# A float32 attention and feed-forward kernel: seven products for eight in all four large matrix products, run in stages over all tokens with operands through DRAM

**Trace summary.** One profiled execution on the slowest core, in us unless ns is written; L12 is line 12 of the kernel. 1 busy time (PEld: TensorE's weight loads), 2 busy tenths in 40 slices (PEclk: granted clock), 3 DMA queues, 4 the chain that ended last, 5 costly groups with the idle time before them and its releaser, 6 DMA issues.

```text
span 903.3 us, 15642 instructions
## 1 busy us (share of the span) xinstructions
PE 888.2 (98%) x6068; PEld 790.6 (88%) x6068; DVE 580.8 (64%) x732; ACT 408.7 (45%) x675; POOL 220.2 (24%) x223
## 2 busy tenths in 40 slices
PE   8999999999799999999999999999999999999998
PEld 7878888787689999999999998889888988988897
DVE  5655555555576676666656688777787676666652
ACT  4544454445434344334433473444444444634333
POOL 0100000002452326232543215331161313113100
PEclk9999999999999999999999999999999999999999
DMA  7444534534331114111421243121314122141201
GB/s 233 138 134 128 163 93 141 158 106 159 94 121 62 37 52 180 48 47 48 161 73 48 70 152 128 62 79 48 140 71 155 55 65 75 48 149 61 70 24 70
DMA packets 62023, 89.19 MB, mean 99 GB/s; under 512 B 29840, under 2 KB 40464, under 8 KB 61200
## 3 DMA queue, kind: packets, MB, share of 16 engines
q1 hardware_dynamic: 61968, 88.45, 30.0%
HBM read 74.13 MB, written 14.30 MB: 98 GB/s over the span
## 4 chain that ended last, share of the span: by engine, by line
PE 49%; DVE 1%; ACT 0%; issue 0%; DVEq 0%; ACTq 0%
PE banks L884 24%; PE banks L935 22%; PE banks L913 3%; DVE wc L205 0%; DVE pg L1112 0%; DVE wprod_lo L1126 0%; DVE c L1138 0%; ACT wc L199 0%; DVE c L1103 0%; ACT stage L1023 0%; DVEq L1102 0%; ACTq L982 0%
## 5 line engine op out<-in xcount | busy, mean ns | idle before, releaser
L884 PE MATMUL banks<-xc,wc 128*128 128x384 f32 x2016 | 404.0, 337 | 5.6 <-ACT s L983 4.3
L884 PEld LDWEIGHTS banks<-xc,wc 128*128 128x128 f32 x2016 | 351.6, 188 | 31.1 <-DVE xc L258 4.7
L983 ACT COPY s<-banks 128x384 f32<-128x384 f32 x144 | 69.3, 481 | 250.2 <-PE banks L884 250.1
L174 POOL TENSOR_TENSOR w_raw<-w_raw 128x256 f32<-128x256 f32 x48 | 37.4, 780 | 450.3 <-DMA w_raw<-in_w_units 450.3
L1103 DVE TENSOR_TENSOR c<-s,banks 128x384 f32<-128x384 f32 x144 | 79.4, 552 | 103.2 <-PE banks L884 64.5
L205 DVE TENSOR_TENSOR wc<-w_raw,wc 128x1024 fp32r<-128x1024 f32 x96 | 116.1, 1217 | 18.0 <-ACT wc L199 17.8
L1112 DVE TENSOR_TENSOR pg<-c,pg 128x384 fp32r<-128x384 f32 x120 | 91.9, 770 | 53.7 <-ACT pg L990 53.3
L935 PE MATMUL banks<-wprod_hi,pg 128*128 128x512 f32 x432 | 113.2, 393 | 0.0
L935 PE MATMUL banks<-wprod_lo,pg 128*128 128x512 f32 x432 | 112.4, 393 | 0.0
L913 PE MATMUL banks<-pg,wprod_hi 128*128 128x256 f32 (+1 forms) x384 | 104.3, 338 | 1.9 <-DVE pg L1112 1.8
L990 ACT CAST pg<-c 128x384 fp32r<-128x384 f32 x120 | 61.8, 515 | 87.2 <-DVE c L1132 48.0
(11 more groups left out here) (67 smaller groups left out, 958.8 us busy)
## 6 DMA issues: line engine op xcount, KB each, us to landing
w_raw<-in_w_units SPq DMA_DIRECT2D x48, 384.0 KB, 3.6
wo_raw<-in_w_out SPq DMA_DIRECT2D x24, 512.0 KB, 3.5
w_raw<-in_w_units SPq DMA_DIRECT2D x48, 128.0 KB, 3.9
k_raw<-in_kT SPq DMA_DIRECT2D x16, 320.0 KB, 3.5
q_raw<-in_qT SPq DMA_DIRECT2D x16, 320.0 KB, 4.0
stage<-r_dram SPq DMA_DIRECT2D x32, 144.0 KB, 3.0
x_raw_dram<-stage SPq DMA_DIRECT2D x16, 288.0 KB, 3.3
x_raw<-x_raw_dram SPq DMA_DIRECT2D x3, 1536.0 KB, 6.6
```

What stands on the lines that cost most here:

```text
L884: last = pe.matmul(bank, ff.wc[u % 2][:, w, i, k * P:(k + 1) * P], x[:, a, k, :], start=(i in (P1, P2, P5) and t == 0 and k == 0), stop=(t ...
L983: act.copy(out[:, :], y_bank).then_inc(copied, 1)
```

**Old kernel.**

| what | value |
|---|---|
| time, median of 3 runs | 902.63 us (901.0 to 904.88) |
| span of the profiled execution | 903.3 us |
| PE busy | 888.2 us, 98% |
| DVE, ACT, POOL busy | 580.8 us, 408.7 us, 220.2 us |
| matmuls of L884, 128x384 | 2016 |
| matmuls of L913, half 128x512 and half 128x256 | 576 |
| matmuls of L935, 128x512 | 864 |
| DMA, mean over the span | 99 GB/s, 89.19 MB |

**Task.**

```python
def _attn_ref(q, k, v, w_phi):              # q, k, v: 4 x 8 x 576 x 64; w_phi: 64 x 128
    def phi(x):
        proj = np.einsum('bhsd,df->bhsf', x, w_phi)
        proj = proj - np.max(np.abs(proj), axis=-1, keepdims=True)
        return np.concatenate([np.exp(proj), np.exp(-proj)], axis=-1)
    q_p, k_p = (phi(q), phi(k))
    kv = np.einsum('bhsf,bhsd->bhfd', k_p, v)
    z = np.sum(k_p, axis=2)
    num = np.einsum('bhsf,bhfd->bhsd', q_p, kv)
    den = np.einsum('bhsf,bhf->bhs', q_p, z)[..., None] + 1e-06
    return (num / den).astype(np.float32)

def _moe_ref(x, w1, w2, w3, w_out):         # x: 2304 x 512, w1, w2: 512 x 1024, w3: 1024 x 1024, w_out: 1024 x 512
    a = x @ w1
    b = x @ w2
    h = a * b @ w3
    return (h @ w_out).astype(np.float32)

def _moe2_ref(x, w_in, w_out):              # w_in: 512 x 2048, w_out: 2048 x 512
    h = x @ w_in
    r = np.maximum(h, 0.0)
    g = r * r
    return (g @ w_out).astype(np.float32)
```

**Change tried.** The second product of each layer is now also done with seven products for eight, so each layer's work is cut into stages over all 2304 tokens: GATE (12 steps), MIX (3 steps), EXPAND (12 steps) and OUT (9 groups). A step computes two groups of the 2 by 2 blocks, with two PSUM banks each out of eight. GpSimd forms the sums of blocks that the next stage needs, and the blocks and the sums, seven tiles for four, are stored to DRAM as float32 and loaded again by the next stage, into rings of 4 (MIX) and 6 (OUT) slots, where ScalarE and VectorE split them. The block sums of the last weight are formed during MIX and also pass through DRAM. All transfers are issued by one queue in the order of the program. In attention, the first weights and tokens of GATE are split earlier, and the product of w3 and w_out is kept as float32 and split at the end of GATE. Most of SBUF is placed by hand.

```diff
+UNIT_PAIRS = 4
+GATE, MIX, EXPAND, OUT = range(4)
+GATE_STEPS = UNIT_PAIRS * SUPERS
+MIX_STEPS = SUPERS
+EXPAND_STEPS = UNIT_PAIRS * SUPERS
+MIX_FIRST = GATE_STEPS
+EXPAND_FIRST = MIX_FIRST + MIX_STEPS
+STEPS = EXPAND_FIRST + EXPAND_STEPS
...
+RING_W, RING_G1, RING_G2 = 10, 4, 6
...
+def stage_of(t):
+    return GATE if t < MIX_FIRST else (MIX if t < EXPAND_FIRST else EXPAND)
...
-                w, a = TERMS[t]
-                last = pe.matmul(acc[b][:, cols], wprod[w][:, j * D_MODEL + n * P:j * D_MODEL + (n + 1) * P],
-                                 pg[u % 2][:, a, 0, tokens], start=(j == 0 and t == 0 and (wide or d == 0)),
-                                 stop=(j == UNITS - 1 and t == 2), skip_group_check=True)
...
-                last = pe.matmul(acc[c], pg[u % 2][:, a, f, c * P:(c + 1) * P],
-                                 wo[u % 2][:, w, f * D_MODEL:(f + 1) * D_MODEL],
-                                 start=(j == 0 and m == 0), stop=(j == UNITS - 1 and m == 5), skip_group_check=True)
...
-            for u in range(1, NU):
-                for i in range(COMBOS):
-                    product(u, i)
-                    fill(u, i)
...
+            def product(t, i, g):
+                q, s = 2 * t + g, t % SUPERS
+                if g == 0:
+                    operands_made(t, i)
+                bank_free(q, i)
+                bank = z_bank(q) if i in (P2, P5, P3) else y_bank(q)
+                st = stage_of(t)
+                inner = UNIT_PAIRS if st == MIX else 2
+                for m, (a, b) in enumerate(TERMS):
+                    for k in range(inner):
+                        if st == GATE:
+                            w, x = w1.half(a, t // SUPERS, i)[:, g, k * P:(k + 1) * P], x1.half(b, s, i)[:, k, :]
+                        elif st == MIX:
+                            w, x = wp.half(a, 0, i)[:, k, g * P:(g + 1) * P], g1.half(b, s, i)[:, k, :]
+                        else:
+                            n = (t - EXPAND_FIRST) // SUPERS
+                            w, x = w2.half(a, n, i)[:, g, k * P:(k + 1) * P], x2.half(b, s, i)[:, k, :]
+                        done = pe.matmul(bank, w, x, start=(i in (P1, P2, P5) and m == 0 and k == 0),
+                                         stop=(m == 2 and k == inner - 1), skip_group_check=True)
+                done.then_inc(prod_done, 1)
+            def out_product(q, i):
+                k = q - OUT_FIRST
+                if k == 0:
+                    pe.wait_ge(wo.lo_made, i + 1)
+                pe.wait_ge(g2.lo_made, COMBOS * k + i + 1)
+                bank_free(q, i)
+                bank = z_bank(q) if i in (P2, P5, P3) else y_bank(q)
+                for m, (a, b) in enumerate(TERMS):
+                    for f in range(KF2 // 2):
+                        done = pe.matmul(bank, g2.half(a, k, i)[:, f, :], wo.half(b, 0, i)[:, f, :],
+                                         start=(i in (P1, P2, P5) and m == 0 and f == 0),
+                                         stop=(m == 2 and f == KF2 // 2 - 1), skip_group_check=True)
+                done.then_inc(prod_done, 1)
...
+            for t in range(1, STEPS):
                 for i in range(COMBOS):
+                    for g in range(2):
+                        product(t, i, g)
+            for q in range(OUT_FIRST, OUT_FIRST + OUT_GROUPS):
+                for i in range(COMBOS):
+                    out_product(q, i)
...
+            def expand_sums(t):
+                q = 2 * t
+                a, b = ex_first[t % 2], ex_second[t % 2]
+                a11, a12, a21, a22 = a[0][:, :, :], a[1][:, :, :], b[0][:, :, :], b[1][:, :, :]
+                s2, s1, s4 = (x[:, :, :] for x in ex_sum)
+                made = sums_before(t)
+                pool.wait_ge(stored[(t - 1) % 2], stored_through(t - 1))
+                group_out(pool, q + 1)
+                pool.tensor_tensor(s1, a21, a22, ALU.add).then_inc(sums_made, 1)
+                pool.wait_ge(sums_made, made + 1)
+                pool.tensor_tensor(s2, s1, a11, ALU.subtract).then_inc(sums_made, 1)
+                pool.wait_ge(sums_made, made + 2)
+                pool.tensor_tensor(s4, a12, s2, ALU.subtract).then_inc(sums_made, 1)
+                pool.tensor_tensor(a21, a11, a21, ALU.subtract).then_inc(sums_made, 1)
...
+            def store_step(t):
+                s = t % SUPERS
+                e = stored[t % 2]
+                made = sums_before(t)
+                if stage_of(t) == GATE:
+                    n = t // SUPERS
...
+                elif stage_of(t) == EXPAND:
+                    n = (t - EXPAND_FIRST) // SUPERS
+                    rows = slice(2 * n, 2 * n + 2)
+                    a, b = ex_first[t % 2], ex_second[t % 2]
+                    sp.wait_ge(out_done, out_count(2 * t + 1))
+                    for i, tile in ((P1, a[0]), (P2, a[1]), (P4, b[1])):
+                        sp.dma_start(g2_dram[s, i, :, rows, :], tile[:, :, :]).then_inc(e, 16)
+                    for k, (i, tile) in enumerate(((P5, ex_sum[1]), (P6, ex_sum[0]), (P3, ex_sum[2]), (P7, b[0]))):
+                        sp.wait_ge(sums_made, made + k + 1)
+                        sp.dma_start(g2_dram[s, i, :, rows, :], tile[:, :, :]).then_inc(e, 16)
...
+            def load_g1(p):
+                s, i = divmod(p, COMBOS)
+                slot = p % RING_G1
+                sp.dma_start(g1.raw[slot][:, :, :], g1_dram[s, i]).then_inc(g1.loaded[slot], 16)
+            def load_y(s):
+                for i in range(COMBOS):
+                    sp.dma_start(x2.raw[x2.slot(s, i)][:, :, :], y_dram[s, i]).then_inc(x2.loaded[s], 16)
+            def load_g2(p):
+                k, i = divmod(p, COMBOS)
+                s, tile = divmod(k, TOKEN_TILES)
+                slot = p % RING_G2
+                sp.dma_start(g2.raw[slot][:, :, :], g2_dram[s, i, :, :, tile * P:(tile + 1) * P])\
+                  .then_inc(g2.loaded[slot], 16)
...
+            def store_wos(r):
+                rows = slice(4 * r, 4 * r + 4)
+                for k, i in enumerate((P5, P6, P4, P7)):
+                    sp.wait_ge(wos_made, 4 * r + k + 1)
+                    sp.dma_start(wo_sum_dram[{P6: 0, P5: 1, P4: 2, P7: 3}[i], :, rows, :], wos[i][:, :, :])\
+                      .then_inc(wos_stored, 16)
+                sp.wait_ge(wos_stored, 64 * (r + 1))
+            def landed(t):
+                sp.wait_ge(stored[t % 2], stored_through(t))
...
+            for t in range(MIX_FIRST, EXPAND_FIRST):
+                s = t - MIX_FIRST
+                if s == 0:
+                    freed(t - 1, P3)
+                    load_g1(3)
+                    load_wos(0)
+                    load_w_top(sp, w2, 0, w2_dram[0])
+                    load_a21(sp, w2, 0, w2_dram[0])
+                    load_a22(sp, w2, 0, w2_dram[0])
+                if s == 2:
+                    sp.wait_ge(wp.lo_made, COMBOS)
+                    landed(t - 2)
+                    load_y(0)
+                for i in range(COMBOS):
+                    p = COMBOS * s + i + RING_G1
+                    if p < COMBOS * SUPERS:
+                        freed(t, i)
+                        if p == COMBOS:
+                            landed(t - 2)
+                        elif p == 2 * COMBOS:
+                            landed(t - 2)
+                        load_g1(p)
+                    if s == 0 and i == P4:
+                        store_wos(0)
+                        load_wos(1)
+                    if s > 0 and i < 2:
+                        store_mix(t - 1, i)
+                    if s == 1 and i == P4:
+                        store_wos(1)
+                    if s == 2 and i == P7:
+                        landed(t - 1)
+                        load_y(1)
...
+                if t == STEPS - 2:
+                    freed(t - 1, P3)
+                    for i in (P1, P2, P6):
+                        load_wo(i)
+                if t == STEPS - 1:
+                    load_wo(P5)
+                    load_wo(P7)
+                    freed(t - 1, P3)
+                    landed(t - 2)
+                    landed(t - 3)
+                    for p in range(3):
+                        load_g2(p)
+                store_step(t)
+            freed(STEPS - 1, P3)
+            load_wo(P4)
+            load_g2(3)
+            load_wo(P3)
+            load_g2(4)
+            load_g2(5)
...
+        def wo_hi(act, i):
+            act.wait_ge(wo.loaded[i], 16)
+            if i >= P5:
+                act.wait_ge(prod_done, products_before(STEPS - 1, P3, 1))
+            elif i >= P2:
+                act.wait_ge(prod_done, products_before(STEPS - 2, P3, 1))
+            make_hi(act, wo, 0, i)
```

More of the change, by code:

```diff
@@ new lines, with __init__, half, slot @@
+class Operand:
+    def __init__(self, at, sem, name, shape, places):
+        self.hi, self.lo, self.raw = [], [], []
+        for i, (hi, lo) in enumerate(places):
+            self.hi.append(at(f"{name}_hi{i}", [P, *shape], hi, F32R))
```

(274 more changed lines are left out.)

1094 lines of the change are left out of this document (594 added, 500 removed).

**Forecast.** The prediction took TensorE to bound the feed-forward part: 902.6 us less 33 us of matmuls plus 24 us of stalls gives about 894 us, between 874 and 922, with chances 0.54 faster, 0.17 same, 0.29 slower.

**After the run.** New time over old: 1.117, so slower.

The kernel after takes 1008.08 us (median of 4 runs, 1004.52 to 1010.51) beside 901.82 us before: a ratio of 1.117 with a 95% interval of 1.114 to 1.121. It is 106 us slower where 894 us was predicted.

The account below looks back on a forecast made before the run.

Parts of the forecast that it names:

- The arithmetic: Second products, gated and squared layers: matmuls go from 101 to 87 us and 200 to 181 us, about 33 us less.
- what comes back at the seams: Stalls at OUT's start, in MIX, and at GATE, EXPAND and the first tokens: 24 us added, nothing left to fill gaps.
- 12 us at the start of OUT: OUT's start: late weight blocks and operands, some 6 MB landing in about 17 us and split, against seven 2.9 us products.
- 7 us in MIX: MIX: about 33 MB in one queue that also waits for GpSimd, 92 us at 360 GB/s against 87 us: 7 us.
- 5 us for EXPAND, GATE and the first tokens: Weight changes in GATE and EXPAND, where a sum waits for its load, and the first tokens: 5 us of stall.
- its mechanism: OUT's start: sync queue waits for four last block sums, about 1.9 us each, before issuing two weight blocks and next operands.
- the rival named in the prediction: DMA bounds MIX and OUT: at 238 GB/s MIX takes 139 us, not 87, total about 939 us; chance of slower 0.29.

**Why the prediction was wrong.**

The four stages are GATE and MIX, the first and the second product of the gated layer, and EXPAND and OUT, those of the squared layer.

**The arithmetic was right.** The prediction took about 33 us off TensorE's matmuls: fewer for the second products, at 0.12 us for 256 columns and 0.173 us for 384. With the reloads of operands and the block sums taken away and all matmuls kept, the kernel takes 898.3 us, and 25.6 us of that is still waiting. MIX then takes 87.4 us, as computed. So the rest would come to about 873 us, an estimate from these two numbers, where the saving alone would have given 902.6 - 33, about 870 us.

**The step that failed is the size of what comes back at the seams.** A seam is a place where TensorE has to wait for the next operands or weights. The prediction said that nothing is left to fill a gap, and named the late issue of loads behind GpSimd's sums, but counted 12 us at the start of OUT, 7 us in MIX and 5 us for EXPAND, GATE and the first tokens, 24 us in all. Measured are 139 us for MIX against 87 us needed, 230 against 175 us for EXPAND and 222 against 181 us for OUT: about 148 us. The prediction priced a seam as one transfer time or one late sum. It did not follow an operand from the slot that comes free, through the queue, the landing, two splits and the product, and did not look for what stands ahead of it at each place. At the start of OUT its mechanism is a part of it: the queue waits for the last four block sums, which take 11.0 us where four at 1.9 us were counted. But two waits of 11.1 and 14.0 us stand there, 25 us in place of 12. With the sums formed and not stored they are 6.0 and 9.3 us, and without sums of the tokens still 11.2 and 8.6 us, so most of them does not come from the sums. In the second wait ScalarE, which has to empty a PSUM bank for TensorE, is itself held up for 20.94 us by the load of a later operand.

**The main cause is waiting for operands that are now reloaded inside the stages.** TensorE stands idle for about 105 us after GATE. With the operands of MIX, the later weights of EXPAND and four of the last weights not reloaded, the time falls from 1008 to 933 us, 75 of the 106 us lost; with these loads went their splits and, in EXPAND, the sums of those weights. In the kernel before, TensorE had two kinds of work to alternate; after, each product of MIX and OUT needs the next operand of a ring of four or six. No run put the alternation back, so that it would cover these waits is argued and not shown.

**In MIX it is the order in one queue more than the bytes.** With 17 operand loads issued from ScalarE's queue as soon as their slots are free, together with the late weight loads of EXPAND, MIX takes 110 us instead of 139 and the kernel 979 us, and TensorE's waits there for the remainders of the operands fall from 21.9 to 1.7 us. The bytes are the smaller part: with 58 MB less traffic MIX takes 120 us and the kernel 988 us, and these waits stay at 22.3 us. The moved loads also have a DMA queue of their own, which no run separates from the order of issue. So the rival named in the prediction, DMA bounding MIX at 139 us, gave the right length of MIX for the wrong reason: the DMA share in MIX was 0.72 at 259 GB/s, and rose to 0.86 at 314 GB/s when the queue was relieved. There is little room behind that: 0.86 of 110 us is about 95 us of transfers, an estimate, beside 87 us of matmuls. Within MIX the block sums of the last weight weigh nearly as much as the order: without them it takes 114 us and the kernel 987 us, though 8.4 MB of traffic go with them, so that the wait and the bytes are not told apart.

**In EXPAND it is the sums and the weights.** Without the block sums of the tokens the kernel takes 970 us and EXPAND 206 us. With the sums formed but not stored it takes 987 us and EXPAND 226 us, so about 18 us come with GpSimd's work itself, and TensorE's waits for VectorE go with it while those for the weights stay at 15 us: VectorE's square of 128x384 takes 1048 ns in the mean beside it and 556 ns without. The section "SBUF: two separate sides" of the page "SBUF — State Buffer" of the Trainium skill says that a VectorE instruction with two inputs in SBUF and a GpSimd instruction that reads SBUF lock each other out for a whole instruction. The traces agree: the square has its tile in SBUF as both inputs and takes 1.62 and 1.77 us when GpSimd adds, while the additions with an input in PSUM stay at 0.54 to 0.56 us:

```profile
745.24 0.56 DVE L1542 TENSOR_TENSOR ex_first<-ex_first,banks 128x384 f32<-128x384 f32 x1 [1.94 <-PE banks L1306]
745.83 1.77 DVE L1581 SCALAR_TENSOR_TENSOR ex_first<-ex_first 128x384 f32<-128x384 f32 x1
747.52 0.54 DVE L1542 TENSOR_TENSOR ex_first<-ex_first,banks 128x384 f32<-128x384 f32 x1
748.10 1.62 DVE L1581 SCALAR_TENSOR_TENSOR ex_first<-ex_first 128x384 f32<-128x384 f32 x1
```
```profile
745.35 1.84 POOL L1208 TENSOR_TENSOR ex_sum<-ex_sum,ex_first 128x768 f32<-128x768 f32 x1
747.26 2.04 POOL L1210 TENSOR_TENSOR ex_sum<-ex_first,ex_sum 128x768 f32<-128x768 f32 x1
```

**Idle time costs twice.** The prediction had no term for the clock. The mean granted clock is 0.84 in MIX, 0.92 in EXPAND and 0.94 in OUT, where it was 1.00 in a stretch of 260 us before that reaches into both layers; behind a wait a matmul of 384 columns takes 0.32 us instead of 0.173. The same 504 and 1008 matmuls of MIX and EXPAND show 103 and 192 us of busy time here, and 88 and 178 us in the kernel without reloads and sums: 30 us more. What is left of the 148 us after the idle time and the end of the program, about 40 us, lies mostly in such slower matmuls, but this figure is a remainder: no run kept TensorE busy through the waits.

The parts overlap and don't add up: single runs gave back 75, 38, 29, 21, 21 and 20 us. With the operands of MIX and the later weights not reloaded EXPAND takes 204 us, without the tokens' sums 206 us, with both and the last weight's sums gone 183 us; how its 55 us divide exactly between late weights and VectorE's slowing stays open.

**What to carry to other kernels.**

Fewer multiplications are worth their matmul time only if the operands still arrive on time; for each stage, follow one operand from free slot to product and compare that with the work that the ring holds. A queue that waits for a landing or for another engine's result holds back every load behind it, so put loads that TensorE needs soon ahead of such waits or into another queue. The same holds for an engine that both splits operands and empties PSUM banks: let it empty the bank before it waits for a load. Price idle time of TensorE with the slower matmuls behind it, and price GpSimd's work with the VectorE instructions that it stretches.

**What the runs showed of the hardware.**

Moving 23 loads to a second issuing engine gained 29 us though all bytes stayed the same. Their issue time, 0.43 us each or some 10 us in all, cannot be the whole of it; the timeline shows waits in program order, such as the 6.6 us for the landing of four stores. VectorE's split of 128x1536 took 1.76 us alone, and two of them in a row took 6.92 us beside GpSimd. In OUT each group of 168 matmuls lost another 0.55 us, before its sixth product, to a copy by ScalarE, 5.0 us in all, in every run.
